# Reordered block work, held weight loads and a GpSimd share of the w2 split in an attention and two-layer expert kernel

## What was changed

- Routing: TensorE transposes the first block's rows before it multiplies the gates into their table, with more multiplications of zeros at other places; the sum that the gate needs moves ahead of a wait; ACT and DVE split the first rows ahead of a part of the weights.
- Blocks: DVE makes the low part of h's first half before w1's first half; ACT does the last third of w1's first half after h's high part.
- Loads: SyncE holds expert 3's load until the second gather has landed, each later load until the scatter's indices of that slot's last block are copied, expert 4's also until the first scatter has landed, and layer 2's expert 1 until the second gather there.
- Layer 2: GpSimd copies (rounds) the first of four w2 chunks of block b + 1, 128x768, which ACT did; the scatter's indices are copied ahead of that.

```diff
-            sp.wait_ge(x_in[0], 16)
+            sp.wait_ge(x_in[0], 32)
             load_expert(sp, NSLOT - 1)
...
                 sp.wait_ge(w2_lo[mo], blocks * W2C)
+                sp.wait_ge(row_free[mo], blocks)
+                if n == NSLOT:
+                    sp.wait_ge(y_stored[0], 16)
...
                 if n == E + 1:
-                    sp.wait_ge(x_in[1], 16)
+                    sp.wait_ge(x_in[1], 32)
@@ GpSimd
+                def scatter_row(b, first=False):
+                    if not first:
+                        pool.wait_ge(y_stored[m], 16 * b)
                     nc.gpsimd.tensor_copy(sidx[:], ...).then_inc(sidx_set[m], 1)
                     pool.wait_ge(sidx_set[m], b + 1)
+                    pool.sem_inc(row_free[m], 1)
...
+                def first_chunk(b, need, s):
+                    pool.wait_ge(experts_in, need)
+                    pool.wait_ge(y_half[m], b + 1)
+                    nc.gpsimd.tensor_copy(w2c[:, HI, 0:KC, :].rearrange("p k n -> p (k n)"),
+                                          w2s[:, bass.ds(s, 1), 0:KC, :].rearrange("p a k n -> p (a k n)")
+                                          ).then_inc(w2_first, 1)
...
-                    with pool.Fori(1, count) as b:
+                    with pool.Fori(1, last) as b:
+                        need, s = chunk_of(b)
                         next_gather(b)
-                        scatter(b)
+                        scatter_row(b)
+                        first_chunk(b, need, s)
+                        scatter_out(b)
@@ ScalarE
                 w1_high(s, 1)
+                x_high(1)
                 w2_high(s, range(0, W2C // 2))
...
-                        w1_high(s, 0)
+                        w1_rows(s, 0, slice(0, KD - 1))
                     h_high(b, 0)
+                    if more:
+                        w1_rows(s, 0, slice(KD - 1, KD)).then_inc(w1_hi[m], 1)
...
-                        w2_high(s, range(W2C // 2))
+                        w2_high(s, range(m, W2C // 2))
@@ TensorE
-                for _ in range(10):
+                for _ in range(12):
                     keep_warm(h_ps[0][:])
...
-                for _ in range(14):
-                    keep_warm(h_ps[0][:])
-                (the gate table's twelve matmuls, and three keep_warm)
+                for _ in range(8):
+                    keep_warm(h_ps[0][:])
                 pe.wait_ge(ctl_ready[m], 1)
...
+                for _ in range(8):
+                    keep_warm(h_ps[0][:])
                 pe.wait_ge(x_in[m], 16)
                 x_transposes()
+                (the gate table's twelve matmuls, and two keep_warm)
...
                     logits_2(count)
+                    (two keep_warm)
                     pe.wait_ge(last_picked, 1)
...
                     ins.then_inc(last_placed, 1)
+                    (six keep_warm)
@@ DVE
+                dve.wait_ge(exp_done[m], 1)
+                nc.vector.tensor_reduce(gate, eq[:], AX.X, ALU.add)
                 dve.wait_ge(rank_filled[m], 1)
...
+                        if m == 0:
+                            dve.wait_ge(w2_hi[m], W2C * b + c + 1)
+                        else:
+                            if c == 0 and not first:
+                                dve.wait_ge(w2_first, b)
+                            dve.wait_ge(w2_hi[m], (W2C - 1) * b + c + 1)
...
                 w1_low(s, 0, 0)
+                x_low(1)
                 w1_low(s, 0, 1)
                 gates_out()
-                x_low(1)
...
+                    h_low(b, 0)
                     if more:
                         w1_low(s, b + 1, 0)
+                    h_low(b, 1)
                     x_low(b + 2)
```

More of the change, by code:

```diff
@@ L221, in rwkv_moe_moe @@
         sidx_set = [sem(f"sidx_set{m}") for m in range(2)]
+        row_free = [sem(f"row_free{m}") for m in range(2)]
         x_in = [sem(f"x_in{m}") for m in range(2)]
@@ L232, in rwkv_moe_moe @@
         w2_lo = [sem(f"w2_lo{m}") for m in range(2)]
+        w2_first = sem("w2_first")
         h_filled = [sem(f"h_filled{m}") for m in range(2)]
@@ L453, in next_gather @@
                     gather(tok[:, bass.ds(b + 2, 1)], b + 2)
-                def scatter(b, first=False, final=False):
+                def scatter_row(b, first=False):
                     if not first:
@@ L461, in scatter, with scatter_out @@
                     pool.wait_ge(sidx_set[m], b + 1)
+                    pool.sem_inc(row_free[m], 1)
+                def scatter_out(b, final=False):
                     if m == 0 and not final:
@@ L471, in scatter, with chunk_of @@
                                             oob_is_err=False).then_inc(y_stored[m], 16)
+                def scatter(b, first=False, final=False):
+                    scatter_row(b, first)
+                    scatter_out(b, final)
+                def chunk_of(b):
+                    return (pool.value_load(ctl[m][0:1, WAIT, bass.ds(b + 1, 1)], min_val=1, max_val=2 * E + 1),
+                            pool.value_load(ctl[m][0:1, SLOT, bass.ds(b + 1, 1)], min_val=0, max_val=NSLOT - 1))
+                def first_chunk(b, need, s):
[4 more added lines that the diff above has]
+                                          ).then_inc(w2_first, 1)
                 pool.wait_ge(x_in[m], 16)
@@ L485, in _ @@
                 else:
-                    scatter(0, first=True)
-                    with pool.Fori(1, count) as b:
-                        next_gather(b)
-                        scatter(b)
+                    need, s = chunk_of(0)
+                    scatter_row(0, first=True)
+                    first_chunk(0, need, s)
+                    scatter_out(0)
+                    with pool.Fori(1, last) as b:
+                        need, s = chunk_of(b)
+                        next_gather(b)
+                        scatter_row(b)
+                        first_chunk(b, need, s)
+                        scatter_out(b)
+                    next_gather(last)
+                    scatter(last)
                 pool.wait_ge(y_stored[m], 16 * count)
@@ L588, in expert_of, with w1_rows @@
                             act.value_load(ctl[m][0:1, SLOT, bass.ds(b, 1)], min_val=0, max_val=NSLOT - 1))
+                def w1_rows(s, f, rows):
+                    cols = slice(f * FH, (f + 1) * FH)
+                    return nc.scalar.activation(w1c[:, HI, rows, cols],
+                                                w1s[:, bass.ds(s, 1), rows, cols].rearrange("p a k n -> p (a k) n"), ACT.Copy)
                 def w1_high(s, f):
[L592 to L595, removed]
+                    w1_rows(s, f, slice(0, KD)).then_inc(w1_hi[m], 1)
                 def w2_high(s, chunks):
@@ L617, in _ @@
                 last = act.value_load(ctl[m][0:1, CUM, E + 2:E + 3], min_val=1, max_val=NBLK - 1)
-                x_high(1)
                 w2_high(s, range(W2C // 2, W2C))
@@ L902, in _ @@
                 last = pe.value_load(ctl[m][0:1, CUM, E + 2:E + 3], min_val=1, max_val=NBLK - 1)
+                for _ in range(8):
+                    keep_warm(h_ps[0][:])
                 pe.wait_ge(x_in[m], 16)
                 x_transposes()
+                pe.wait_ge(gate_split[m], 1)
+                for t in range(NT):
+                    ins = nc.tensor.matmul(gate_ps, in_slot[:, t, :], of_gate[:, t].rearrange("p a b -> p (a b)"),
+                                           start=(t == 0), stop=(t == NT - 1))
+                ins.then_inc(gate_filled[m], 1)
+                for _ in range(2):
+                    keep_warm(h_ps[0][:])
                 if m == 0:
@@ L916, in _ @@
                     ins.then_inc(last_placed, 1)
+                    for _ in range(6):
+                        keep_warm(h_ps[0][:])
         @block.vector
@@ L1144, in _ @@
                                                ).then_inc(ctl_ready[m], 1)
-                dve.wait_ge(exp_done[m], 1)
-                step(nc.vector.tensor_reduce(gate, eq[:], AX.X, ALU.add))
                 step(nc.vector.tensor_scalar_add(gate, gate, 1e-9))
@@ L1184, in w1_low, with w2_low @@
                                             w1c[:, HI, :, cols].bitcast(F32), ALU.subtract).then_inc(w1_lo[m], 1)
-                def w2_low(s, b):
+                def w2_low(s, b, first=False):
                     for c in range(W2C):
                         ks = slice(KC * c, KC * c + KC)
-                        dve.wait_ge(w2_hi[m], W2C * b + c + 1)
+                        if m == 0:
[4 more added lines that the diff above has]
+                            dve.wait_ge(w2_hi[m], (W2C - 1) * b + c + 1)
                         nc.vector.tensor_tensor(w2c[:, LO, ks, :].rearrange("p k n -> p (k n)"),
@@ L1209, in _ @@
                 gates_out()
-                x_low(1)
-                w2_low(s, 0)
+                w2_low(s, 0, first=True)
                 def logits_row(n):
@@ L1216, in logits_row, with h_low @@
```

(5 more changed lines are left out.)

## The computation

```python
def _moe_ref(x, modality_id, w_gate, modality_bias, w1, w2):      # layer 1
    logits = x @ w_gate + modality_bias[modality_id]
    e_idx = np.argmax(logits, axis=1)
    ...                                   # gate_w: softmax probability of the expert chosen
    for e in range(E):
        mask = e_idx == e
        h = np.maximum(x[mask] @ w1[e], 0.0)
        out[mask] = gate_w[mask, None] * (h @ w2[e])

def _moe2_ref(x, w_gate, w1, w2, capacity):                        # layer 2, the same with
    logits = x @ w_gate                                            # at most capacity tokens
    ...                                                            # an expert, in order
    h = np.maximum(np.einsum('ecd,edf->ecf', disp, w1), 0.0)
    y = np.einsum('ecf,efd->ecd', h, w2)
    ...

x = _moe_ref(attention(...), ...)         # float32 in and out
return _moe2_ref(x, ...)
```

## Baseline

| what | value |
|---|---|
| median of three runs | 442.56 us |
| the profiled execution's own time | 445.61 us |
| its span | 443.8 us |
| mean granted TensorE clock | 0.974 |
| busy in the span: PE, DVE, ACT, POOL | 93%, 83%, 74%, 26% |
| 125 to 250 us (layer 1, 125.00 us): PE, DVE, ACT busy | 122.36, 101.04, 105.33 us |
| 250 to 275 us (between the layers, 25.00 us): PE, DVE, ACT busy, clock | 16.60, 18.36, 6.41 us, 0.83 |
| 290 to 443.8 us (layer 2, 153.80 us): PE, DVE, ACT, POOL busy | 143.86, 126.53, 127.58, 56.61 us |
| last gate-scaled result row on ACT starts, chain of waits | 434.34 us |
| one GpSimd copy of 128x384 float32 (L389), before the layers | 498 ns |

### Profiler output for the unedited kernel

How to read it: one execution, slowest core, us unless ns; L and a number is a source line. 1 busy time by engine, 2 the same in 40 slices (tenths; PEclk the granted TensorE clock), 3 DMA queues, 4 the chain that set the end, 5 groups by cost and what they waited for, 6 DMA issues and landing times.

```text
span 443.8 us, 9217 instructions
## 1 busy us (share of the span) xinstructions
PE 410.7 (93%) x2844; PEld 349.7 (79%) x2848; DVE 368.2 (83%) x547; ACT 328.9 (74%) x556; POOL 115.8 (26%) x151
## 2 busy tenths in 40 slices
PE   8899999778999999998999956999999999999991
PEld 4788888637979998887998833888889988888891
DVE  7899998688878887886888769799898898998870
ACT  1776677337878888887888405699988988999860
POOL 4000000012333333332333201234333443433330
PEclk9999999989999999999999978899999999999997
DMA  8997983618810057772110068685767865010000
GB/s 314 291 347 278 311 309 118 206 48 298 303 41 28 27 169 239 240 251 83 33 41 19 19 173 288 183 304 210 285 216 269 271 222 172 12 40 29 23 18 5
DMA packets 40227, 74.69 MB, mean 168 GB/s; under 512 B 8804, under 2 KB 27582, under 8 KB 40208
## 3 DMA queue, kind: packets, MB, share of 16 engines
q1 hardware_dynamic: 34560, 64.86, 43.0%
q0 software_dynamic: 4096, 9.55, 6.6%
q10 hardware_dynamic: 1552, 0.05, 0.2%
HBM read 69.25 MB, written 8.36 MB: 175 GB/s over the span
## 4 chain that ended last, share of the span: by engine, by line
PE 66%; DVE 16%; DMA 7%; issue 4%; ACT 3%; POOL 1%; ACTq 0%; POOLq 0%; DVEq 0%
PE bank L886 17%; PE bank L858 16%; PE bank L893 8%; PE bank L871 8%; PE bank L845 5%; DMA x_rows<-yrow,sidx 5%; PE bank L676 3%; DVE A L1006 2%; PE bank L823 2%; PE bank L837 2%; DVE K L980 2%; DMA out_dram<-yrow,sidx 2%; DVE pre L975 1%; DVE Q L980 1%; DVE suf L973 1%
## 5 line engine op out<-in xcount | busy, mean ns | idle before, releaser
L1182 DVE TENSOR_TENSOR w_parts<-w1s,w_parts 128x1536 fp32r<-128x1536 f32 x60 | 105.4, 1760 | 23.6 <-ACT w_parts L593 23.6
L1190 DVE TENSOR_TENSOR w_parts<-w2s,w_parts 128x768 fp32r<-128x768 f32 x120 | 107.1, 952 | 3.6 <-ACT w_parts L600 3.6
L886 PE MATMUL bank<-w_parts,hT_hi 128*128 128x384 f32 x480 | 103.9, 347 | 0.4 <-ACT hT_hi L630 0.4
L593 ACT ACTIVATE w_parts<-w1s 128x1536 fp32r x60 | 88.7, 1481 | 17.9 <-SPq L350 9.3
L858 PE MATMUL bank<-w_parts,xT_hi 128*128 128x512 f32 x360 | 97.3, 400 | 1.3 <-ACT xT_hi L607 1.3
L600 ACT ACTIVATE w_parts<-w2s 128x768 fp32r x120 | 94.1, 835 | 0.0
L886 PEld LDWEIGHTS bank<-w_parts,hT_hi 128*128 128x128 f32 x480 | 81.0, 188 | 3.6 <-issue 0.9
L858 PEld LDWEIGHTS bank<-w_parts,xT_hi 128*128 128x128 f32 x360 | 67.0, 191 | 13.9 <-DVE w_parts L1182 1.1
L1227 DVE TENSOR_TENSOR hT_lo<-bank,hT_hi 128x512 fp32r<-128x512 f32 x60 | 41.3, 688 | 20.6 <-ACT hT_hi L630 20.6
L630 ACT ACTIVATE hT_hi<-bank 128x512 fp32r<-128x512 f32 x60 | 35.8, 596 | 26.9 <-PE bank L845 26.6
L871 PE MATMUL bank<-w_parts,xT_lo 128*128 128x512 f32 x180 | 55.7, 418 | 0.0
(11 more groups left out here) (159 smaller groups left out, 492.2 us busy)
## 6 DMA issues: line engine op xcount, KB each, us to landing
w1s<-in_moe_w_dram SPq DMA_DIRECT2D x13, 1536.0 KB, 6.8
w2s<-in_moe_w_dram SPq DMA_DIRECT2D x13, 1536.0 KB, 6.8
rkt<-in_rk_dram SPq DMA_DIRECT2D x8, 768.0 KB, 6.3
w1s<-in_moe_w_dram SPq DMA_DIRECT2D x6, 768.0 KB, 8.2
w2s<-in_moe_w_dram SPq DMA_DIRECT2D x6, 768.0 KB, 7.9
wt<-in_w_dram SPq DMA_DIRECT2D x8, 416.0 KB, 4.7
vt<-in_v_dram SPq DMA_DIRECT2D x8, 288.0 KB, 4.9
x_rows<-out_rows SPq DMA_DIRECT2D x1, 1152.0 KB, 7.3
```

The lines of the kernel that those rows point to most:

```text
L593: nc.scalar.activation(w1c[:, HI, :, cols], w1s[:, bass.ds(s, 1), :, cols].rearrange("p a k n -> p (a k) n"), ACT.Copy).then_inc(w1_hi[m], 1)
L886: nc.tensor.matmul(y_ps[:, 0:DM], hT[HI][:, q, :], w2c[:, z, q, :], start=(q == 0 and z == HI), stop=False)
L1182: nc.vector.tensor_tensor(w1c[:, LO, :, cols], w1s[:, bass.ds(s, 1), :, cols].rearrange("p a k n -> p (a k) n"), w1c[:, HI, :, cols].bitca ...
L1190: nc.vector.tensor_tensor(w2c[:, LO, ks, :].rearrange("p k n -> p (k n)"), w2s[:, bass.ds(s, 1), ks, :].rearrange("p a k n -> p (a k n)"), ...
```

## Expected

The prediction took TensorE to bound the block loops in both layers, leaving gains at the layers' starts. Its terms, 2.3 + 2.1 + 1.5 + 0.3 - 1.2 = 5.0 us off 442.56, gave 437.5 us, range 434.0 to 441.8.

## On the chip

Run time went down by 0.52%.

Over 20 runs each, on several chips, the changed kernel took 442.36 us (median, 437.72 to 443.70) and the kernel before 443.54 us (440.84 to 446.23). The ratio is 0.9948, 95% interval 0.9925 to 0.9970: faster by 0.52%, or 2.3 us. The two plain medians are only 1.2 us apart, so the size of the gain is known to about a microsecond. The prediction was 5.0 us, from 442.56 to 437.5, with a range of 434.0 to 441.8; the median lies outside it.

What follows compares the result with a forecast made beforehand.

Steps and rivals of the forecast that it cites:

- the gain at layer 2's start: Start of layer 2: 2.1 us from DVE's earlier w1 split, 1.5 us from the clock, 0.3 us from gate sum and loads.
- the price of GpSimd's w2 chunk: Layer 2 blocks: GpSimd's copy of 768 columns takes 1.0 us and blocks DVE, which just fits; 1.2 us charged in all.
- The loops are bound by TensorE: Block loops of both layers: TensorE hardly pauses, 9.74 us a block in layer 2, so moved work wins almost nothing.
- Layer 1's start: Start of layer 1: 2.3 us won, 1.2 by an earlier first w1 matmul and 1.10 by no wait for the second gather.
- an earlier first matmul: Layer 1: with transposes and x's split ahead of the gate table, the first w1 matmul comes near 99.2, 1.2 us earlier.
- the gather's wait: Layer 1: the 1.10 us wait for the second gather goes when expert 3's load is held.
- an earlier split on DVE: Layer 2's start: DVE splits w1 from 272.66, so TensorE starts at about 274.3 instead of 276.42, 2.1 us won.
- the clock: Layer 2's first six matmuls, 2.92 us against 1.55 steady: filling TensorE's idle time raises the granted clock, 1.5 us won.
- the gate sum and steadier loads: The gate sum made earlier and steadier loads give some 0.3 us.
- The block order: New order of splits on ACT and DVE in the blocks: the prediction gave it no gain.
- The way to the other side: Layer 2: DVE's old waits stay, the chunk adds 0.9 us to each of 14 blocks, 449 us; chance of slower 0.08.

## Afterwards

### Why the prediction was right in direction and too large

The change was forecast to win 6.2 us at the layers' starts, lose 1.2 us to GpSimd's chunk, and so gain 5.0 us. It gained 2.3 us (0.9948 of before). In the two traces the starts won 3.93 us by the first result row of layer 2 (the gate-scaled row that ACT writes at a block's end), and 1.69 us were given back in that layer's other 15 blocks. The main cause of the shortfall is the step that failed, the gain at layer 2's start: 3.9 us were counted, 2.32 came, because the sum followed TensorE, while ACT, which waits for the load of the layer's first weights, ended last. The second is the price of GpSimd's w2 chunk: 1.2 us counted, 1.92 measured. With the chunk undone those 15 blocks took 145.78 us instead of 147.70, and put alone on the kernel before it made that 0.77% slower. The forecast also started about 1 us low: the median of three runs was 442.56 us, that of 20 was 443.54.

**The loops are bound by TensorE, and moved work wins nothing there.** Right, as long as the chunk is left out: then a block of layer 2 takes 9.71 us in either order, as before, and the new block order alone measured 1.0026, no difference. With the chunk, DVE paced eight blocks of the changed kernel.

**Layer 1's start wins 2.3 us (1.2 from an earlier first matmul, 1.1 from the gather's wait).** The number was right at the second block, 2.39 us, but the path was not the one added up. The first matmul came 1.29 us earlier, yet ACT's first relu came at 102.92 us, 102.75 before, held by 0.88 us in which it waits for nothing that the profile shows. With the new routing alone the first matmul was as early (99.20), and the second block's row came at 124.07 us, 123.67 before. With the held loads alone it came at 121.34, 2.33 us earlier, though 0.5 us of that is a layer 1 that began sooner (ACT's first split of w1 at 95.13 us, 95.62 before). So, in one trace of each, the held load brings most of this gain. By the layer's end 1.61 us were left, less than single traces of the same layer 1 code differ by (250.92 to 254.43 us). The loop still stops, a few times, at a scatter that shares the DMA engines with an expert's load: the next scatter's indices wait for it to land, and the result row for them. The chain of waits of before, from 120 to 210 us, has

```profile
116.48 6.34 DMA x_rows<-yrow,sidx
...
160.25 6.05 DMA x_rows<-yrow,sidx
166.47 0.81 POOL sidx L459
...
193.21 7.81 DMA x_rows<-yrow,sidx
```

and that of the changed kernel, from 110 to 210 us,

```profile
125.79 6.22 DMA x_rows<-yrow,sidx
...
169.79 6.55 DMA x_rows<-yrow,sidx
...
192.33 6.72 DMA x_rows<-yrow,sidx
```

where the kernel before's median scatter in the layer lands in 3.9 us. Three blocks of layer 1 are long in both, by 1.2 to 2.5 us each; the held loads moved these collisions and did not remove them.

**Layer 2's start wins 3.9 us more (2.1 for an earlier split on DVE, 1.5 for the clock, 0.3 for the gate sum and steadier loads).** This step failed most: 2.32 us. The first w1 matmul came 20.13 us after layer 1's last result row, 21.93 before, a gain of 1.80 where 2.4 was counted: DVE's split now waits 0.65 us for ACT's. The six matmuls took 1.66 us instead of 2.92, and the next three 0.84 instead of 1.44, as hoped; the granted clock from 275 to 290 us was 1.00 instead of 0.82. But of these 1.86 us only 0.52 reached the first result row.

The prediction took TensorE's time as won without asking who ends last once it is faster. It is ACT. ACT starts on the layer's weights when the first expert's load has landed, 16.68 us after layer 1's last result row and 16.37 before, so nothing was won there; and from that start it needs 7.48 us to its first relu, of which 1.31 are time ahead of its loop in which the code loads registers. With the old routing and the six matmuls in 1.65 us, as in the trace with only the block order changed, the relu came 23.93 us after layer 1's last row; with only the routing changed the first matmul came 1.65 us sooner and the relu at 23.94. The time between the layers' result rows was 31.65 and 31.68 us. So in these traces the earlier first matmul is worth nothing, and what was won between the layers, 31.52 instead of 33.84 us, is no more than what the slow clock had cost in the kernel before.

That slow clock was also read from one execution. With the held loads alone, or the chunk alone, and the routing of before, the six matmuls took 2.92 us again, with the block order alone 1.65; that last execution was the fastest of its ten (441.71 us, median 444.53). So the old routing has the slow start in some executions and not in others, and a mean gain is less than what the one trace offered. The runs go with this: of the 73 executions of the kernel before that ran beside the experiments, the eight with a mean granted clock of 0.981 or 0.982 took 441.0 us (median), while the medians of its three sets were 444.4 to 444.5, a wider gap than the change's whole gain. The new routing makes a high clock more frequent: the mean granted clock is 0.983 over the changed kernel's 20 runs and with the new routing alone, and 0.974 or just under in the kernel before, with the held loads alone and with the block order alone. How much time this brings isn't settled, as the routing alone measured 1.0017. The Trainium skill, in "TensorE: Matmul & The Clock Gate", Part 1, says that the number of slow matmuls differs from run to run of the same kernel. These traces go with it: 2.92 against 1.65 us with the same routing.

**GpSimd's chunk costs 1.0 us of DVE's time in a block, which just fits, 1.2 us in all.** The mechanism was right and the size was off: 1.92 us in the traces. The 8.5 us of DVE work in a block of 9.74 doesn't follow from the two numbers given for it (126.53 of 153.80 us is 8.0 in 9.74, with the layer's idle end counted in), but it is near what the changed kernel's blocks show, 8.56. The copy, estimated at 1.0 us, takes 0.83 when DVE leaves it alone. The sum counted that copy and left out what stands before it in GpSimd's queue. The copy of the scatter's indices too reads memory and is held up by DVE, so DVE waited 1.43 us for the chunk in eight blocks, and the pace there was 9.99 us. That GpSimd and DVE exclude each other is shown in two traces: with zeros written instead of weights copied, DVE's wait is gone and all blocks take 9.71 us; with the weights copied to a tile that nobody reads, DVE's four w2 operations last 4.19 us instead of 3.56. The Trainium skill's "SBUF — State Buffer", in "Who interferes with whom", says that a DVE instruction with two inputs in this memory contends with a GpSimd instruction that reads it, and not with one that only writes. The traces agree: 0.74 us for the fill under DVE's operation and 2.44 us for the copy.

**The block order was given no part.** Half right. Alone it wins nothing, but it shields TensorE from a late DVE: with the chunk and the old order in layer 2 the kernel took 1.0080 of before, and its 15 blocks 150.57 us, as TensorE then waited for h's low part (5.1 us in 13 waits).

**The way to the other side: the chunk adds 0.9 us to each of 14 blocks, 12.6 us lost, 449 us.** It did not come. The worst that was seen, the old order with the chunk, lost 4.3 us in the blocks against the kernel with neither the chunk nor the new order (150.57 and 146.24).

What stays open: how the starts' gain divides in the runs' times. Routing and held loads together, without chunk and order, measured 0.9968, alone 1.0017 and 1.0016, each uncertain by 0.3 to 0.4%. Nor is the chunk's cost in the new order settled by the times: 0.9948 with it and 0.9920 without have overlapping intervals, and the kernel with neither chunk nor new order, at 0.9968, was not faster than the changed one.

### What to carry to other kernels

Before work goes to an engine off the critical path, add up for the busiest engine of the pair its work and every wait that the new handshake brings, with what stands ahead of it in the helper's queue; here the slack was spent at the first late scatter, and the loop, then paced by DVE, kept itself in the bad phase for eight blocks. When a start is made faster, list who ends last after it, from the load that starts each engine on: weight loads, register loads and conversions that were hidden come up. Take a price that hangs on the clock from several executions, not from one.

### What the runs showed of the hardware

A GpSimd indirect DMA issue is stretched by a DVE subtraction with both inputs on chip: 1.05 us with none over it, 1.8 to 2.4 us in layer 2 when DVE's 1.76 us operation had started first, ending some 0.9 us after it. The Trainium skill, in "SBUF — State Buffer", "Who interferes with whom", tells of a probe in which such an operation didn't hold up GpSimd's DMAs. Here the issue took longer each time, and the next GpSimd instruction started only at its end (342.31 after 339.94 + 2.36).

Which of the two goes first can hang on hundredths of a microsecond, in two instances of the changed kernel's trace. An index copy at 342.31, with DVE's operation recorded at 342.35, lost and took 1.83 us; one at 382.27, with DVE's at 382.32, won and took 0.19 us.
